# Attention scores as three fp32r products of split q and k, alternating between the two heads' rows

**Trace summary.** How to read it: one execution, slowest core, us unless ns; L and a number is a source line. 1 busy time by engine, 2 the same in 40 slices (tenths; PEclk the granted TensorE clock), 3 DMA queues, 4 the chain that set the end, 5 groups by cost and what they waited for, 6 DMA issues and landing times.

```text
span 1167.6 us, 17935 instructions
## 1 busy us (share of the span) xinstructions
PE 1099.3 (94%) x6226; PEld 912.5 (78%) x6227; DVE 426.1 (36%) x1054; ACT 386.0 (33%) x754; POOL 127.2 (11%) x155
## 2 busy tenths in 40 slices
PE   6999999945999999999977999999999999999998
PEld 4777777624888998899966887887887887887886
DVE  4545555584122233222336333223323223323222
ACT  3555555513112233211433442222222222222222
POOL 4000000028100012000214231000000100000000
PEclk9999999966999999999998999999999999999999
DMA  7565560537931215111112002001000100000000
GB/s 242 162 204 175 169 207 11 218 106 280 401 114 36 72 36 180 59 49 36 36 62 65 1 20 81 10 1 47 27 1 36 36 0 36 0 0 36 1 1 36
DMA packets 44419, 95.92 MB, mean 82 GB/s; under 512 B 7376, under 2 KB 11472, under 8 KB 43856
## 3 DMA queue, kind: packets, MB, share of 16 engines
q1 hardware_dynamic: 40368, 82.14, 20.9%
q0 software_dynamic: 4000, 13.11, 3.4%
HBM read 54.35 MB, written 40.89 MB: 82 GB/s over the span
## 4 chain that ended last, share of the span: by engine, by line
PE 89%; DVE 3%; DMA 2%; ACT 2%; POOL 1%; issue 1%; POOLq 0%; SPq 0%; DVEq 0%; ACTq 0%
PE banks L1405 21%; PE banks L1391 21%; PE banks L1340 13%; PE banks L1353 12%; PE banks L1205 7%; PE banks L1167 5%; PE banks L1186 5%; DMA w_raw<-in_w 2%; PE banks L1292 1%; PE banks L1328 1%; PE banks L1378 1%; PE banks L1216 1%; DVE g_lo L1134 1%; DVE g L1131 1%; ACT relu L737 1%
## 5 line engine op out<-in xcount | busy, mean ns | idle before, releaser
L1131 DVE SCALAR_TENSOR_TENSOR g<-relu,banks 128x512 f32<-128x512 f32 x96 | 66.1, 688 | 286.1 <-ACT relu L737 286.1
L737 ACT ACTIVATE relu<-banks,three 128x512 f32<-128x512 f32 x96 | 66.1, 689 | 294.2 <-PE banks L1391 294.2
L1405 PE MATMUL banks<-w_out_hi,g_hi 128*128 128x512 f32 x384 | 152.7, 398 | 2.9 <-DVE g_lo L1134 2.9
L1391 PE MATMUL banks<-yt_hi,w_in_hi 128*128 128x512 f32 x384 | 149.5, 389 | 1.5 <-DVE yt_lo L1113 1.5
L1405 PE MATMUL banks<-w_out_lo,g_hi 128*128 128x512 f32 x384 | 149.8, 390 | 0.0
L1405 PE MATMUL banks<-w_out_hi,g_lo 128*128 128x512 f32 x384 | 149.7, 390 | 0.0
L1391 PE MATMUL banks<-yt_hi,w_in_lo 128*128 128x512 f32 x384 | 149.5, 389 | 0.0
L1391 PE MATMUL banks<-yt_lo,w_in_hi 128*128 128x512 f32 x384 | 149.4, 389 | 0.0
L1340 PE MATMUL banks<-xe_hi,w_hi 128*128 128x256 f32 x448 | 128.8, 287 | 6.2 <-DVE xe_lo L1065 4.3
L1340 PE MATMUL banks<-xe_lo,w_hi 128*128 128x256 f32 x448 | 127.7, 285 | 0.0
L1340 PE MATMUL banks<-xe_hi,w_lo 128*128 128x256 f32 x448 | 127.6, 285 | 0.0
(11 more groups left out here) (189 smaller groups left out, 1624.0 us busy)
## 6 DMA issues: line engine op xcount, KB each, us to landing
qk_raw<-in_qk_t SPq DMA_DIRECT2D x16, 778.0 KB, 5.7
w_raw<-in_w SPq DMA_DIRECT2D x24, 512.0 KB, 12.3
x_sorted<-zeros SPq DMA_DIRECT2D x20, 512.0 KB, 7.0
xe<-x_sorted SPq DMA_DIRECT2D x14, 512.0 KB, 4.0
y_sorted<-ye SPq DMA_DIRECT2D x14, 512.0 KB, 3.0
v_raw<-in_v SPq DMA_DIRECT2D x16, 384.0 KB, 8.2
x_plain<-x_all SPq DMA_DIRECT2D x4, 1536.0 KB, 13.0
out_y<-od SPq DMA_DIRECT2D x6, 1024.0 KB, 4.3
```

What stands on the lines that cost most here:

```text
L737: nc.scalar.activation(relu3[:, j % 2, :], bank[j % 2][:], ACT.Relu, bias=three[:]).then_inc(f_relu, 1)
L1131: nc.vector.scalar_tensor_tensor(g6[:, j % 2, :], relu3[:, j % 2, :], 6.0, bank[j % 2][:], ALU.min, ALU.mult).then_inc(g6_ready, 1)
L1391: last = nc.tensor.matmul(bank[j % 2][:], w[:, c, j * P:(j + 1) * P], y[:, p, c, :], start=n == 0, stop=n == 3 * KC - 1)
L1405: last = nc.tensor.matmul(bank[4 + r][:], g[:, j % 2, r * P:(r + 1) * P], w[:, j, :], start=j == 0 and n == 0, stop=j == J2 - 1 and n == 2)
```

**Timings so far.**

| what | before |
|---|---|
| median of 3 runs | 1169.37 us (1168.92 to 1170.41) |
| the profiled execution's own time, its span | 1169.48 us, 1167.6 us |
| mean granted TensorE clock | 0.974 |
| busy share: PE, PEld, DVE, ACT, POOL | 94%, 78%, 36%, 33%, 11% |
| chain that ended last, by engine | PE 89%, DVE 3%, DMA 2%, ACT 2%, POOL 1% |
| chain, lines of the attention: L1205, L1167, L1186 | 7%, 5%, 5% |
| chain, L1340 (1344 fp32r products, 256 columns) | 13% |

**Reference program.**

```python
def _attn_ref(q, k, v, n_sink, window):          # q, k, v: 4 x 8 heads x 768 x 64, float32
    scores = scale * np.matmul(q, k.transpose(0, 1, 3, 2))
    ...                                          # keep the first 4 keys and a window of 128
    scores = np.where(keep, scores, -1000000000.0)
    scores = scores - np.max(scores, axis=-1, keepdims=True)
    a = np.exp(scores)
    a = a / (np.sum(a, axis=-1, keepdims=True) + 1e-09)
    return np.matmul(a, v).astype(np.float32)

def reference(...):
    x = attn_out.transpose(0, 2, 1, 3).reshape(B * S, H * D)   # 3072 x 512
    x = _moe_ref(x=x, **moe_kwargs)              # top 1 of 8 experts, 512 -> 1024 -> 512, relu
    return _moe2_ref(x=x, **moe2_kwargs)         # h * relu6(h + 3) / 6 between two dense layers
```

**Change tried.** ScalarE copies each pair's q and k into an fp32r tile `qk_hi`, in two pieces of 768 and 788 columns; GpSimd subtracts it from `qk_raw` into a second fp32r tile `qk_lo`. Each float32 score matmul becomes three fp32r ones (high q with high k, high q with low k, low q with high k), issued alternately for the two heads. The first score of a pair now waits for GpSimd's two subtractions, not for the load. Loads into `qk_raw` wait for the subtractions, not for the scores.

```diff
+        qk_hi = sf("qk_hi", [P, 2, QK], F32R)
+        qk_lo = sf("qk_lo", [P, 2, QK], F32R)
...
             def load_pair(i):
                 if i >= 3:
-                    sp.wait_ge(scores, 2 * BLOCKS * (i - 2))
+                    sp.wait_ge(qk_low, 2 * (i - 2))
...
+            def low_part(i, lo, hi, n):
+                pool.wait_ge(qk_high, 2 * i + n)
+                if i >= 2:
+                    pool.wait_ge(scores, 2 * (i - 1) * BLOCKS)
+                nc.gpsimd.tensor_tensor(qk_lo[:, i % 2, lo:hi], qk_raw[:, i % 3, lo:hi], qk_hi[:, i % 2, lo:hi],
+                                        ALU.subtract).then_inc(qk_low, 1)
+
             def band_attention():
-                with_ones(0)
-                with_ones(1)
+                for i in range(2):
+                    low_part(i, 0, S, 1)
+                    low_part(i, S, QK, 2)
+                    with_ones(i)
                 for i in range(PAIRS):
                     pack_sinks(i)
                     if i + 2 < PAIRS:
                         with_ones(i + 2)
+                        low_part(i + 2, 0, S, 1)
+                        low_part(i + 2, S, QK, 2)
...
+            def high_part(i, lo, hi):
+                if lo == 0:
+                    act.wait_ge(kq_loaded[i % 3], 16 * (i // 3 + 1))
+                    if i >= 2:
+                        act.wait_ge(scores, 2 * (i - 1) * BLOCKS)
+                nc.scalar.copy(qk_hi[:, i % 2, lo:hi], qk_raw[:, i % 3, lo:hi]).then_inc(qk_high, 1)
...
             def band_attention():
+                for i in range(2):
+                    high_part(i, 0, S)
+                    high_part(i, S, QK)
                 for t in range(UNITS + 1):
+                    i, u = t // BLOCKS, t % BLOCKS
                     if t < UNITS:
                         exp(t)
+                    if 1 <= i < PAIRS - 1 and u in (0, 1):
+                        high_part(i + 1, u * S, QK if u else S)
                     if t > 0 and (t - 1) % BLOCKS in BY_ACT:
                         copy_turned(t - 1)
...
                 if u == 0:
-                    pe.wait_ge(kq_loaded[i % 3], 16 * (i // 3 + 1))
+                    pe.wait_ge(qk_low, 2 * (i + 1))
...
-                for a in range(2):
-                    rows = slice(a * D, (a + 1) * D)
-                    nc.tensor.matmul(s_bank[2 * (t % 2) + a][:, 0:w], qk_raw[rows, i % 3, u * P:(u + 1) * P],
-                                     qk_raw[rows, i % 3, S + lo:S + lo + w], start=True, stop=True).then_inc(scores, 1)
+                for n, (q, k) in enumerate(((qk_hi, qk_hi), (qk_hi, qk_lo), (qk_lo, qk_hi))):
+                    for a in range(2):
+                        rows = slice(a * D, (a + 1) * D)
+                        last = nc.tensor.matmul(s_bank[2 * (t % 2) + a][:, 0:w], q[rows, i % 2, u * P:(u + 1) * P],
+                                                k[rows, i % 2, S + lo:S + lo + w], start=n == 0, stop=n == 2)
+                        if n == 2:
+                            last.then_inc(scores, 1)
```

More of the change, by code:

```diff
@@ L211, in attention_to_experts_program @@
         kq_loaded = [sem(f"kq_loaded{i}") for i in range(3)]
+        qk_high = sem("qk_high")
+        qk_low = sem("qk_low")
         v_loaded = [sem("v_loaded0"), sem("v_loaded1")]
```

**Outcome.** Slower: a run takes 0.79% more time than it did.

The change made the kernel slower: the ratio to the kernel before is 1.0079, 95% interval [1.0052, 1.0107], which is about 9.3 us, from executions of 1178.94 and 1180.05 us against four of the kernel before with a mean of 1170.22 us (median 1169.89).

The account below looks back on a forecast made before the run. TensorE was taken to set the attention's pace. A net loss of 10 us in 14 pairs, a gain of 0.8 us in two pairs and 4 us more at the start summed to plus 13 us: 1182.5 us, range 1175 to 1191.

Parts of the forecast that it names:

- On TensorE little is to be had: Attention scores: two heads already run side by side, so three fp32r rounds take about 0.54 us a block instead of 0.64.
- The gain of 0.4 us a pair: TensorE's scores in a pair: 0.1 us less in five blocks, 0.1 us more in the narrow block.
- GpSimd takes it back: Between values copy and next pair's scores: subtractions of about 4.0 us take back more than TensorE's 0.4 us a pair.
- The gap that they have to fit: From the end of GpSimd's values copy to the next pair's first scores: 3.3 us, 3.0 with three faster blocks between.
- The wait: TensorE before a pair's first scores: waits some 1.1 us a pair for GpSimd's subtractions.
- The net loss: Attention pairs: 0.7 us lost a pair in 14 pairs, 10 us in all.
- The start: First scores, at 10.02 us before: wait for subtractions that begin about when GpSimd's constants are done, 4 us more.
- The sum: Whole kernel: plus 13 us, so 1182.5 us; slower given a chance of 0.85.
- ScalarE's copies are free: ScalarE in the attention: its copies fall into its idle time; no cost was put on them.

**Why the prediction was right.**

The cause of the loss is GpSimd. The two subtractions that make the low parts take 3.65 us, and the change puts them behind the copy of the values, between the products with the values that release this copy and the next pair's first scores. That stretch grows from 4.11 to 4.48 us, TensorE waits at its end in each of 14 pairs, and the pair goes from 12.42 to 12.69 us. With the subtractions merely put ahead of the copy the pair takes 12.06 us. In a kernel whose first pair keeps its float32 scores, GpSimd's order of the change took 1176.85 us and the subtractions ahead of the copy 1167.58, ratios of 1.0065 and 0.9979 to the kernel before on the same chip.

- **On TensorE little is to be had.** Right, and nearly to size. The prediction put a wide block at 0.54 us instead of 0.64, from four weight loads in flight at once, which showed that the two heads already ran side by side; it measured 0.55. The gain of 0.4 us a pair measured 0.36, with the subtractions left out (a pair at 12.06 us). That alternation is not what makes the heads overlap was shown by issuing the three products of one head ahead of the other's: 12.11 us a pair, against 12.07 with alternation.
- **GpSimd takes it back.** Right in place and way, too large in size. The subtractions were scaled from a group of 512 columns at 1322 ns to 4.0 us; they took 3.65 (1.82 and 1.87 each, so not in proportion to the columns). The gap that they have to fit was put at 3.0 us, and it measured 3.03 with the subtractions out of the way (from 135.48, the end of the copy, to 138.51). The wait was put at 1.1 us a pair, though 4.0 less 3.0 gives 1.0. It is the 0.63 us by which the pair of the change, 12.69, exceeds that with the subtractions out of the way, 12.06. The net loss came to 0.27 us a pair instead of 0.7: about 4 us in 14 pairs, not 10. This is the term that was mis-sized: a wait is the difference of two long stretches, and 0.35 us too much in one is more than half of the wait that was there.
- **The start.** Predicted as 4 us, for the two subtractions ahead of the first scores. The first scores moved by 4.84 us (10.02 to 14.86), and the first values copy of the steady part by 4.09 (27.37 to 31.46). That 4 came out is partly luck: those two subtractions took 4.86 us, some 1.2 more than all later pairs (the last section has why that may be), and part of the delay was made good by 31 us.
- **The sum.** At the last sink products of the attention the change is 7.7 us behind (211.31 to 219.02): 4.1 from the start and the rest from the pairs. The span is 9.6 us longer. The other 1.9 us arise behind the attention, where the prediction had nothing. At the first product of the dense layers the change is 8.2 us behind (623.52 to 631.75), so 0.5 us come in between and 1.4 in the dense layers, whose code is the same. From that product to the end it is 544.1 us in the kernel before and 545.5 in the change, but 544.1 too in the kernel with the same split and float32 products ahead of it. So the 1.4 us need not be the change's; what makes them was not tried. 13 us were forecast and 9.3 measured, inside the range of 1175 to 1191, and that it came so near is partly luck: the pairs cost some 6 us less than forecast, and 1.9 us that were in no term came on top.
- **ScalarE's copies are free.** Right: with the copies and three rounds but no subtractions two executions took 1166.37 and 1165.88 us, under the kernel before.
- **What was not foreseen.** The prediction took TensorE's pace as given. Two of the four executions of the change took 1205.17 and 1224.83 us, which is more than all that the prediction summed. In kernels whose first scores are fp32r products too, two traces of such executions have half pace far into the attention, until 64 and 108 us; for the change itself it is inferred.

**What to carry to other kernels.**

When a change hands work to an idle engine, look at the instruction that it is queued behind: GpSimd was busy for 11% of the time and still cost 0.63 us a pair, as its new work stood behind a copy that TensorE releases late, while the inputs had lain ready before. Before splitting a matmul into faster passes, count how many loads and products are in flight; two heads on different rows already shared the array. And other matmuls at the start can cost more than the delay itself, so look at the spread of the times as well as at their middle.

**What the runs showed of the hardware.**

**The pace of TensorE after the start is not the same in every execution.** The kernels begin at half pace: in the kernel before four transposes take 0.72 us to load at 14.77 us, and 0.42 later. There the step to full pace comes at 17.55 us, in the profiled execution of the change at 22.41. In the profiled execution of 1189.36 us (the change with the subtractions ahead of the copy) it comes at 64.12 us:

```profile
61.44 0.71 PEld L1217 LDWEIGHTS banks<-ident,probs 128*128 128x128 f32 x4 [0.23 <-issue]
...
65.53 0.42 PEld L1217 LDWEIGHTS banks<-ident,probs 128*128 128x128 f32 x4
```

Until then a pair takes 21.88 us (values copies at 38.82 and 60.70) instead of 12.06. The windows of the same execution (busy us of PE, PEld, DVE, ACT, POOL with instructions; PEclk, DMA share, GB/s) show that TensorE was not idle meanwhile:

```profile
30.00:60.00 30.00, 30.00 (x149) 26.37 (x147) 8.26 (x36) 11.70 (x24) 6.56 (x5) 1.00 0.36 117
...
90.00:120.00 30.00, 30.00 (x271) 25.87 (x269) 16.51 (x72) 21.73 (x47) 11.48 (x10) 1.00 0.70 211
```

149 matmul records in 30 us against 271, both fully busy, and PEclk says 1.00 in both: in this stretch the column does not show the level, the durations do. The trace's record of the granted clock begins only with the rise at 64.12 us, and the column counts what lies before it as full, as it does in the other traces; so the mean clock of this long execution is 0.974, as in the kernel before. The Trainium skill, "TensorE: Matmul & The Clock Gate", Part 1, says that the gate's events in a trace have been seen to be unreliable and that the clock has been seen stuck at a quarter for over 50 us. Here the event stands where the durations change, and the long stretch, 49 us from the first score at 14.84 us, is at half.

It goes with what TensorE does in its first microseconds. Of 16 executions of four kernels that begin with fp32r scores (the change, the same with the subtractions ahead of the copy, that with the heads one after the other, and the high parts alone), 10 took 1186 us or more. None of the 29 of the kernel before did, none of ten with the first pair in float32 and the subtractions ahead of the copy, and none of nine with float32 products ahead of the first fp32r score. Of five with the first pair in float32 and GpSimd's order of the change one did, but by a fall after a normal start, of which the next paragraph tells. The kernel with the high part alone, whose scores begin at 11.67 us, had two of four, so a start as late as 14.86 us is not needed for it. Two of the ten left a trace, the one above and one of 1210.35 us at half pace until 108 us; that the other eight, among them 1205.17 and 1224.83 us of the change itself, have the same cause is inferred. Why fp32r scores at the start should do this is open.

**Full pace can also be lost.** In the execution of 1202.35 us (first pair in float32, GpSimd in the order of the change) the level fell at about 46 us, straight after TensorE had waited 0.96 us for the subtractions, and came back at about 107 us. The timeline has that wait and the one of the pair before, and here the windows show the level, PEclk 0.50, the lower of the two:

```profile
32.59 0.33 PE L1207 MATMUL banks<-qk_hi 64*128 64x128 f32 x2 [0.57 <-POOL qk_lo L552]
...
45.68 0.33 PE L1207 MATMUL banks<-qk_hi 64*128 64x128 f32 x2 [0.96 <-POOL qk_lo L552]
...
46.16 1.12 PE L1228 MATMUL banks<-ident,probs 128*128 128x128 f32 x4
...
60.00:100.00 40.00, 40.00 (x198) 33.52 (x198) 12.46 (x54) 16.38 (x34) 9.26 (x8) 0.50 0.38 113
```

The transposes of 46.16 us already take 1.12 us, which is half pace. One execution does not show that the wait caused the fall. The other pairs at full pace had the same wait without a fall, but with at most 0.6 us it was shorter. It was not tried further.

**A DVE copy probably held GpSimd up.** The first two subtractions of the change took 4.86 us together, all later pairs about 3.65, and they began at 9.94 us, while a DVE copy ran from 9.02 to 11.34 us. In the kernel before the first two values copies, at the same time beside the same DVE copy, took 2.85 us together, where later ones take 0.83 each:

```profile
9.02 2.32 DVE L852 COPY v_band<-band_form 64x4160 f32<-64x4160 f32 x1 [2.53 <-POOL band_form L528]
...
9.95 2.85 POOL L532 COPY v_one<-v_raw 128x768 f32<-128x768 f32 x2 [0.96 <-POOL band_form L524]
```

The first line is of the change, the second of the kernel before. The Trainium skill, "SBUF — State Buffer", "Who interferes with whom", says that a DVE copy in a two-port mode and a GpSimd instruction lock each other out for the whole instruction. The 1.2 us more, in both kernels, fit the 1.4 us that were left of the copy. No run moved the DVE copy, so it is not shown.
